# Gated linear attention fused with two MLPs: another order of the lead-in and of the first chunk's side work

### What is the reference?

```python
f = 1.0 / (1.0 + np.exp(-f_logit))
for t in range(S):
    state = f[:, :, t, :, None] * state + np.einsum('bhd,bhe->bhde', k[:, :, t], v[:, :, t])
    y[:, :, t] = np.einsum('bhd,bhde->bhe', q[:, :, t], state)
...
rms = np.sqrt(np.mean(x * x, axis=-1, keepdims=True) + 1e-06)
xn = x / rms * rms_g
g = xn @ w_gate
silu = g * (1.0 / (1.0 + np.exp(-g)))
x2 = silu * (xn @ w_val) @ w_out
...
r = np.maximum(x2 @ w_in, 0.0)
return r * r @ w_out2
```

### Which lines change?

Lead-in: the fillers, transposes and outputs of units 0 and 1 stand in another order, the state product of unit 1 stands behind the first gate product, both units' x is turned in the bank of the value product, and unit 1's masked scores have a tile of their own. The k product of units 0 and 1 is VectorE's. Windows of units 2 to 7 begin one or two gaps earlier. The state is decayed in the window of the unit before. Weight tiles 6 to 11 are split in steps 8 to 13, not 4 to 9.

```diff
+            return VAL if u < LEAD else bank_set(u)[2]
...
-        bases = {u: 3 * LATE * (u // 2 - 1) + 2 + 8 * (u % 2) for u in range(LEAD, 2 * B)}
+        bases = {u: 3 * LATE * (u // 2 - 1) + 1 + 7 * (u % 2) for u in range(LEAD, 2 * B)}
...
+        def masked(u):
+            return hraw[0][:].rearrange("s a t -> s (a t)") if u == 1 else att[:]
...
@@ TensorE, turn_x
-                elif u != 1:
+                elif u >= LEAD:
                     pe.wait_ge(kgn_copied, u + 1)
+                elif u > 0:
+                    pe.wait_ge(x_scaled, u)
...
@@ TensorE, lead-in
             scores(0)
-            keep_clock(10)
+            turn_k(0)
+            keep_clock(3)
+            outputs(0)
+            keep_clock(4)
             scores(1)
-            outputs(0)
+            turn_k(1)
+            turn_x(0)
             outputs(1)
-            turn_k(0)
-            turn_x(0)
-            turn_k(1)
             new_state(0)
+            keep_clock(5)
             turn_x(1)
-            new_state(1)
-            keep_clock(4)
+            keep_clock(6)
...
                 up(GATE, 3 * j, c, tokens).then_inc(gate_up, 1)
+                if n == 0:
+                    new_state(1)
                 attention(3 * n)
...
@@ ScalarE, lead-in
             split_w1(0)
+            copy_kgn(0)
+            squares(0)
             gate_rev(2)
+            normalize(0)
             gate_fwd(2)
-            squares(0)
-            normalize(0)
-            copy_kgn(0)
             squares(1)
+            split_x(0)
             normalize(1)
-            split_x(0)
+            copy_kgn(1)
+            split_x(1)
             split_w1(1)
-            split_x(1)
-            copy_kgn(1)
...
-                if n + PRE < J1:
+                if n + PRE < LATE:
                     split_w1(n + PRE)
+                if LATE <= n - PRE < J1:
+                    split_w1(n - PRE)
...
@@ VectorE, new function, and lead-in
+            def gate_k(u):
+                dve.wait_ge(qk_loaded[u % IN], 16)
+                dve.wait_ge(rev_made, u + 1)
+                nc.vector.tensor_tensor(cols(u, KEY, P * PAIRS), cols(u, KEY), cols(u, REV), ALU.mult).then_inc(k_gated, 1)
...
-                    if u > 0:
+                    if u > 1:
                         dve.wait_ge(y_made, u)
...
             inverse(0)
+            gate_k(0)
             decay_over_end(0)
             gate_q(0)
             decay_to_end(1)
-            inverse(1)
-            decay_over_end(1)
             dve.wait_ge(causal_loaded, 16)
             mask(0)
+            inverse(1)
+            gate_k(1)
+            decay_over_end(1)
             gate_q(1)
             mask(1)
-            least_decay(0)
             split_w1(0)
-            decay_to_end(2)
-            inverse(2)
             dve.wait_ge(gcol_loaded, 16)
             scale_x(0)
+            least_decay(0)
+            decay_to_end(2)
             split_x(0)
-            decay_over_end(2)
+            inverse(2)
             scale_x(1)
             least_decay(1)
             split_x(1)
-            gate_q(2)
             split_w1(1)
             add_state(0)
+            decay_over_end(2)
+            gate_q(2)
             add_state(1)
...
@@ GpSimd
-                    if at == 0 and u >= B:
-                        decay_state(u)
                     if at == 2:
                         rstd(u)
                     if at == 3 and u + 1 < UNITS:
                         gate_k(u + 1)
                         chunk_decay(u + 1)
+                        if u + 1 >= B:
+                            decay_state(u + 1)
...
-            gate_k(0)
-            gate_k(1)
...
-                if LATE <= n + PRE < J1:
-                    split_w1(n + PRE)
+                if LATE <= n - PRE < J1:
+                    split_w1(n - PRE)
```

More of the change, by code:

```diff
@@ L148, in turn_bank, with turned_x @@
         def turn_bank(u):
-            return VAL if u == 1 else bank_set(u)[2]
+            return VAL if u < LEAD else bank_set(u)[2]
+        def turned_x(u):
+            return banks[turn_bank(u)][:, 0:DM]
         def set_before(u):
@@ L312, in outputs @@
                                          start=(p == 0), stop=False, skip_group_check=True)
-                    mm = nc.tensor.matmul(p_y[:, bass.ts(h, D)], att[:, bass.ts(h, P)], v[:, h, :],
+                    mm = nc.tensor.matmul(p_y[:, bass.ts(h, D)], masked(u)[:, bass.ts(h, P)], v[:, h, :],
                                           start=(u < B and h == 0), stop=(h == H - 1), skip_group_check=True)
@@ L328, in turn_x @@
                     pe.wait_ge(x_scaled, u)
-                elif u != 1:
+                elif u >= LEAD:
                     pe.wait_ge(kgn_copied, u + 1)
+                elif u > 0:
+                    pe.wait_ge(x_scaled, u)
                 for t in range(KT):
-                    mm = nc.tensor.transpose(banks[turn_bank(u)][:, bass.ts(t, P)], normed(u)[:, bass.ts(t, P)], ident[:])
+                    mm = nc.tensor.transpose(turned_x(u)[:, bass.ts(t, P)], normed(u)[:, bass.ts(t, P)], ident[:])
                 mm.then_inc(x_turned, 1)
@@ L637, in mask @@
                     dve.wait_ge(scores_made, 2 * u + 1 + half)
-                    if u > 0:
+                    if u > 1:
                         dve.wait_ge(y_made, u)
                     nc.vector.tensor_tensor(
-                        att[:].rearrange("s (a h t) -> s a h t", a=PAIRS, h=2)[:, :, half, :],
+                        masked(u).rearrange("s (a h t) -> s a h t", a=PAIRS, h=2)[:, :, half, :],
                         banks[bank_set(u)[half]][:].rearrange("s (h t) -> s h t", h=4),
@@ L657, in scale_x @@
                 nc.vector.tensor_tensor(x_cols(u, LO, xraw),
-                                        banks[turn_bank(u)][:, 0:DM].rearrange("p (k t) -> p k t", k=KT),
+                                        turned_x(u).rearrange("p (k t) -> p k t", k=KT),
                                         gcol[:].unsqueeze(2).to_broadcast([P, KT, P]), ALU.mult).then_inc(x_scaled, 1)
```

### Where does the old version spend its time?

How to read it: one execution, slowest core, us unless ns; L and a number is a source line. 1 busy time by engine, 2 the same in 40 slices (tenths; PEclk the granted TensorE clock), 3 DMA queues, 4 the chain that set the end, 5 groups by cost and what they waited for, 6 DMA issues and landing times.

```text
span 1003.5 us, 12639 instructions
## 1 busy us (share of the span) xinstructions
PE 980.7 (98%) x5168; PEld 830.0 (83%) x5168; DVE 397.1 (40%) x576; ACT 361.2 (36%) x631; POOL 173.9 (17%) x195
## 2 busy tenths in 40 slices
PE   7989999999999999999999999999999999999996
PEld 7888888888888888888888888888888888888885
DVE  5765434443434334433322225434334333343331
ACT  4554334332433333333323334333333333332322
POOL 2366111111112021111201343101001010010000
PEclk9899999999999999999999999999999999999999
DMA  9713112111212022211002332020020010200101
GB/s 336 251 51 101 50 51 82 51 50 50 83 50 71 30 84 83 66 26 57 1 1 88 104 104 81 1 63 1 1 64 0 32 32 1 63 1 1 32 1 35
DMA packets 34704, 58.47 MB, mean 58 GB/s; under 512 B 2640, under 2 KB 23888, under 8 KB 34640
## 3 DMA queue, kind: packets, MB, share of 16 engines
q1 hardware_dynamic: 34208, 57.47, 18.1%
q10 hardware_dynamic: 432, 0.13, 0.1%
HBM read 48.15 MB, written 9.44 MB: 57 GB/s over the span
## 4 chain that ended last, share of the span: by engine, by line
PE 92%; POOL 2%; issue 2%; DVE 2%; ACT 1%; DMA 0%; DVEq 0%; POOLq 0%; ACTq 0%
PE bank L351 27%; PE bank L383 20%; PE bank L447 20%; PE bank L365 14%; PE bank L313 4%; PE bank L289 2%; PE bank L311 2%; PE bank L321 2%; PE bank L299 1%; POOL wts L792 1%; PE bank L332 1%; POOL fqk L759 1%; DMA fqk<-in_qkf 0%; DVE fqk L606 0%; ACT wts L497 0%
## 5 line engine op out<-in xcount | busy, mean ns | idle before, releaser
L351 PE MATMUL bank<-xp,wts 128*128 128x512 f32 (+1 forms) x1404 | 316.1, 376 | 3.5 <-POOL xp L787 3.3
L351 PEld LDWEIGHTS bank<-xp,wts 128*128 128x128 f32 x1404 | 247.7, 189 | 49.5 <-POOL xp L787 3.9
L447 PE MATMUL bank<-xp,wts 128*128 128x512 f32 x864 | 211.4, 389 | 0.0
L383 PE MATMUL bank<-hp,wts 128*128 128x512 f32 x864 | 211.1, 389 | 0.0
L511 ACT CAST hp<-hp_raw 128x512 fp32r<-128x512 f32 (+1 forms) x174 | 105.4, 606 | 243.0 <-DVE hp_raw L732 155.4
L383 PEld LDWEIGHTS bank<-hp,wts 128*128 128x128 f32 x864 | 162.2, 188 | 33.7
L447 PEld LDWEIGHTS bank<-xp,wts 128*128 128x128 f32 x864 | 162.2, 188 | 33.7
L365 PE MATMUL bank<-hp,wts 128*128 128x512 f32 (+1 forms) x702 | 163.3, 377 | 0.0
L674 DVE TENSOR_TENSOR hp<-hp_raw,hp 128x512 fp32r<-128x512 f32 (+1 forms) x174 | 120.7, 694 | 92.8 <-ACT hp L511 92.7
L750 DVE TENSOR_TENSOR hp_raw<-act_out 128x512 f32<-128x512 f32 x96 | 80.8, 842 | 178.7 <-ACT act_out L588 178.7
L732 DVE TENSOR_TENSOR hp_raw<-bank,act_out 128x512 f32<-128x512 f32 (+1 forms) x78 | 50.7, 650 | 249.5 <-PE bank L351 247.8
(11 more groups left out here) (65 smaller groups left out, 582.6 us busy)
## 6 DMA issues: line engine op xcount, KB each, us to landing
fqk<-in_qkf SPq DMA_DIRECT2D x24, 512.0 KB, 5.2
wts_raw<-in_w SPq DMA_DIRECT2D x12, 576.0 KB, 11.1
fqk<-in_qkf SPq DMA_DIRECT2D x24, 258.0 KB, 4.0
fqk<-in_qkf SPq DMA_DIRECT2D x24, 256.0 KB, 2.6
wts_raw<-in_w SPq DMA_DIRECT2D x16, 384.0 KB, 3.4
vn<-in_vt SPq DMA_DIRECT2D x24, 192.0 KB, 5.2
x2d<-x2s SPq DMA_DIRECT2D x6, 768.0 KB, 4.5
xp_raw<-x2d SPq DMA_DIRECT2D x6, 768.0 KB, 4.4
```

Source lines behind the costliest of these rows:

```text
L351: mm = nc.tensor.matmul(banks[bank][:, 0:tokens.size], wts[:, slot, wpart, bass.ts(t, P)], xp[c % 2][:, xpart, t, tokens], start=(i == 0), ...
L383: mm = nc.tensor.matmul(banks[ACC2[t]][:], wts[:, 2 * j + 1, wpart, bass.ts(t, P)], hp[(N1 + m) % HS][:, hpart, :], start=(j == 0 and i == 0),
L447: mm = nc.tensor.matmul(banks[UP2[m % 4]][:], wts[:, 2 * j, wpart, bass.ts(t, P)], xp[g % 2][:, xpart, t, :], start=(i == 0), stop=(i == 3 ...
```

### How long did it take before?

| | |
|---|---|
| time, median of 3 runs | 1004.18 us (1004.03 to 1007.58) |
| profiled execution | 1005.23 us, span 1003.5 us |
| PE busy | 980.7 us, 98% |
| VectorE, ScalarE, GpSimd busy | 397.1, 361.2, 173.9 us |
| chain that ended last, TensorE's share | 92% |
| DMA, first 35 us | all queues full, about 375 GB/s |
| PE idle from 100 to 1000 us | about 6.7 us, most of it in the last 10 us |

### What was expected?

TensorE was taken to bound the kernel, busy 980.7 of 1003.5 us, with time to gain only in the first 100 us. 1004.2 less 7 (lead-in) and 4 (first chunk), plus 0.6 (DMA), gave 993.8 us, range 990.0 to 998.0.

### What happened to the run time?

| | before | after |
|---|---|---|
| time, median | 1005.46 us (1004.03 to 1007.58) | 996.00 us (994.65 to 996.50) |
| span of the profiled execution | 1003.5 us | 994.7 us |
| first weight product starts (end of the lead-in) | 33.07 us | 25.87 us |
| first product over 512 tokens starts (step 12) | 97.41 us | 89.96 us |
| from there to the end of the span | 906.1 us | 904.7 us |

The account below looks back on a forecast made before the run.

Parts of the forecast that it names:

- 7 us from the lead-in: Before the first weight product: reordering and moving the k product to VectorE start it 7 us earlier.
- 4 us from the first chunk: First chunk: later splits, earlier windows and earlier decay take away about 4 of 6.7 us of TensorE waits.
- The first step: Lead-in: the first weight product starts at 26 us instead of 33.07 us.
- The second step: After the lead-in: whatever TensorE gains in the first 100 us, here 7 us, should reach the kernel's end.
- 0.6 us for DMA: Lead-in: 0.6 us added to the time, as DMA runs full until 35 us and brings unit 3's inputs no sooner.
- the stretch at half clock should shrink or go: Lead-in: with TensorE denser and fillers fitting into waits, its half-clock stretch shrinks or goes; no separate size given.
- 6.7 us of waits: First chunk: TensorE waits 3.3, 1.8 and 1.6 us, each time behind a 2.7 to 3.5 us weight split on GpSimd.
- the rest returns as waits on VectorE: First chunk: what remains of 6.7 us after about 4 go returns as waits on VectorE, nearly full between 35 and 55 us.
- The strongest way to the other side: Steps of units 4 to 6: six late splits each hold TensorE 2.7 us, low clock stays; about 1013 us; slower: 0.02.

Follow-up runs that it names:

- the first-chunk part alone: Kernel before with earlier windows of units 2 to 7, decay one unit ahead, weight tiles 6 to 11 split in steps 8 to 13; 996.59 us.

### Why the prediction came out right in time and wrong in its reasons

The forecast was 993.8 us (990 to 998) from 1004.2 us; measured were 996.0 us against 1005.5 us. Direction and time were right, but the sum, 7 us from the lead-in and 4 us from the first chunk, had its terms the wrong way round: between the spans of the traced executions the first-chunk part alone made 7.8 us (1003.5 to 995.7) and the lead-in on top of it 1.0 us (to 994.7). The two misses cancelled, so it was luck that the total came out so close.

**The main cause.** The gain comes from the first chunk: the windows of units 2 to 7 begin one or two gaps earlier and the state is decayed in the window of the unit before. With these two alone, the old lead-in and the old places of the weight splits kept, the kernel took 997.3 us (ratio to the kernel before, timed beside it, 0.991; span 995.8 us); with the late splits added 996.6 us (ratio 0.990); the whole change took 996.0 us (ratio 0.989). In the whole change TensorE's waits for the split of x (3.3 us), the decayed state (1.8 us) and xs (1.6 us), work that goes through GpSimd, are all gone.

**The lead-in: 7 us earlier, and what TensorE gains there should reach the end.** The first step held: the forecast start of the weight products was 26 us, the measured one 25.87 us, against 33.07 us before. The scan that took 2.21 us beside GpSimd's k product took 1.22 us with that product on VectorE. The second step failed. With the new lead-in alone the kernel took 1005.4 us, 0.2% less than before (ratio 0.998), and step 12, where the first chunk's halves end, started at 98.1 us against 97.4 us before. In that trace small waits had cut the lead of 7.1 us to 2.4 us by 44.6 us, and a low clock from 87.8 to 94.7 us, which the traced execution of before did not have, took the rest. Added to the first-chunk part, the lead-in moved the start of step 12 from 91.1 to 90.0 us: 1.2 of 7.2 us.

**0.6 us for DMA, which brings unit 3's inputs no sooner.** This was the right mechanism at a sixth of its size or less. The queue is full until 35 us in either kernel, so unit 3's gate logits were there for ScalarE only at 34.8 us (34.7 us in the kernel with the new lead-in alone), although the products began at 25.9 us. ScalarE stood 3.4 us for them in front of the copy that unit 2's state product needs; TensorE stood 1.9 us, and its clock was at the low level (0.5 of full) from 35.7 to 42.5 us, so that 18 matmuls took 4.19 us and not 2.4. With unit 3's loads issued before the last four weight tiles, and the same bytes, the wait and the low clock were gone and the time was 992.7 us, a span of 990.8 against 994.7 us. So the term was 3.9 us, not 0.6. Without it the lead-in is worth 5.2 us over the first-chunk part alone (step 12 at 85.96 against 91.13 us); no run issued these loads earlier in a kernel with the old lead-in, where ScalarE waited for them 0.2 us at most.

**TensorE is denser in the lead-in, so the stretch at half clock should shrink or go.** It left its old place (23.3 to 33.5 us) and came back in the middle of the new wait. With unit 3's loads in front that wait was gone and so was the stretch; with the new lead-in alone, where the wait was 0.6 us, the clock was at 1.00 there too. The Trainium skill, "TensorE: Matmul & The Clock Gate", section "Part 1: The HAM clock gate", says that the clock has two states and that activity releases the throttle: by that rule filling the wait keeps the clock, and the trace agrees, 1.00 in the same stretch with the wait removed. A wait alone does not decide it, though: TensorE's longest, 2.2 us at 64.6 us in the kernel before, was followed by 1.00.

**The first chunk: 6.7 us of waits, each behind a weight split on GpSimd, of which later splits, earlier windows and earlier decay take about 4; the rest returns as waits on VectorE.** That the waits in the first chunk stood behind a split was read correctly, but 1.04 of the 6.7 us lie outside it, at 144.9 us, where GpSimd had stood idle for 8.6 us before it split unit 7's x:

```profile
143.72 1.08 POOL L787 TENSOR_TENSOR xp<-xp_raw,xp 128x384 fp32r<-128x384 f32 x1 [8.56 <-ACT xp L493]
...
144.86 4.38 PE L351 MATMUL bank<-xp,wts 128*128 128x512 f32 x18 [1.04 <-POOL xp L787]
```

That the place of the splits was the main cure was wrong. With the late splits alone the kernel took 1006.8 us (ratio 0.999): they took away 2.4 us of waits, which the medians do not show, but the decay stood behind another tile's split and cost the same 1.8 us. What helps is to have the unit's work done before it is due. Late splits with the earlier decay took 1000.7 us, 6.1 us less than late splits alone, which is more than the wait of 1.8 us: behind that wait the clock had gone low, from 88 to 98 us in the traced execution. With the windows too the time fell by another 4.1 us. The waits that went with them are 2.4 us, the one at 144.9 us among them, against a new one of 0.8 us; much of the rest is a low clock in the lead-in that lasted until 37 us in the one trace and 29.3 us in the other. Nothing returned as waits on VectorE: from 45 to 100 us TensorE was busy for all but 0.04 us in the kernel after.

**The strongest way to the other side**, six late splits that each hold up TensorE, did not occur: no wait of TensorE on GpSimd is left after.

**What the forecast took as given.** The traced execution of before had no low clock behind the wait for the decayed state (1.00 from 85 to 95 us), so only the wait itself was priced. Other executions of the same kernel took 1002.8 to 1011.9 us, with a mean clock of 0.995 down to 0.984, the slower ones at the lower clock. That they had a low stretch behind this wait is what the traces of two close relatives (the late splits alone, the lead-in alone) suggest. But a longer low stretch in the lead-in would lower the mean too: in kernels with the old lead-in it lasted from about 7 us to 17 us. With the late splits alone 17 us there and 10 us behind the wait gave a mean of 0.984, with late splits and earlier decay 17 us there and none later gave 0.989. No trace of a slow execution of before itself shows which it had. Nor did a run take out the wait for unit 2's q product (1.0 us at 30.2 us), which every kernel with the new lead-in has.

### What carries over to other kernels?

When work in front of a pipeline is shortened, ask when the next inputs land: here 7.2 us won at the start were worth 1.2 us until the loads were put into the order in which they are needed. Where a short job waits behind a long one on an in-order engine, moving the long one may only change which short job it meets; start the short one earlier, here a unit ahead. Price a wait of TensorE with the low clock that can follow it: 1.9 us of wait took some 4 us in all.

### What did the runs show of the hardware that was not expected?

Waits of TensorE of under 2 us went with a low clock lasting longer than they did: 6.8 us with the 1.9 us wait that ended at 36.6 us in the kernel after, 6.8 us behind the 1.8 us wait that ended at 85.6 us in the kernel with the lead-in alone (it began 2.2 us after the wait's end), 10.2 us behind the 1.8 us wait that ended at 87.5 us in the kernel with the late splits alone, and none after the same 1.8 us wait in the traced execution of before, nor after the longer one of 2.2 us at 64.6 us there. While it lasts, a state product takes 1.99 to 2.02 us and not 1.10 us. So the same wait cost more in one trace than in another. With these waits gone the times also lay closer together, 995.6 to 997.4 us with the first-chunk part alone against 1002.8 to 1011.9 us before, but these are 4 runs against 19.

The scan on VectorE took 2.21 us when a product of two tensors ran on GpSimd for the first 1.1 us of it, and 1.22 us without one. The Trainium skill, "GPSIMD Engine Reference", section "Specifications", says that GpSimd shares its SBUF interfaces with VectorE, with contention when VectorE's instruction has two SBUF inputs; the trace agrees, since this scan reads two.
